# Where two heads' output halves are joined: one PSUM copy by ACT, and the shift and the adds in two steps on GpSimd

## What was changed

For the pairs 0 to 6 the second head's bank is copied whole to `o_cross` by one ACT instruction, which waits for GpSimd's add of the first head's halves. GpSimd adds the first head's low half right after its shift, later shifts the second head's high part to partitions 64 to 127 of `o_main`, and adds the low part there. The last pair keeps the old form. GpSimd's step also waits for its own mixing once (`mixed`, 2).

```diff
--- before.py
+++ after.py
@@ -225,6 +225,8 @@
         widened = sem("widened")
         inv_copied = sem("inv_copied")
         shifted = sem("shifted")
+        low_summed = sem("low_summed")
+        high_shifted = sem("high_shifted")
         x_summed = sem("x_summed")
         x_parts = sem("x_parts")
         tail_ready = sem("tail_ready")
@@ -594,10 +596,25 @@
                                         ALU.mult).then_inc(shifted, 1)
                 pool.wait_ge(shifted, 2 * p + c + 1)
 
-            def add_parts(p, c):
+            def add_low(p, c):
+
+                nc.gpsimd.tensor_tensor(o_main[0:64, c], o_main[0:64, c], o_cross[0:64, c],
+                                        ALU.add).then_inc(low_summed, 1)
+                pool.wait_ge(low_summed, 2 * p + c + 1)
+
+            def add_parts(p, c, last=False):
 
                 pool.wait_ge(ot_copied, 4 * p + 3 + c)
-                nc.gpsimd.tensor_tensor(o_main[:, c], o_main[:, c], o_cross[:, c], ALU.add).then_inc(x_summed, 1)
+                if last:
+                    nc.gpsimd.tensor_tensor(o_main[:, c], o_main[:, c], o_cross[:, c], ALU.add).then_inc(x_summed, 1)
+                    return
+                pool.wait_ge(widened, 4 * p + 3 + c)
+                nc.gpsimd.tensor_tensor(o_main[64:128, c], o_cross[0:64, c], ones[0:64, :].to_broadcast([64, HALF]),
+                                        ALU.mult).then_inc(high_shifted, 1)
+                pool.wait_ge(high_shifted, 2 * p + c + 1)
+                nc.gpsimd.tensor_tensor(o_main[64:128, c], o_main[64:128, c], o_cross[64:128, c],
+                                        ALU.add).then_inc(x_summed, 1)
+                pool.wait_ge(x_summed, 2 * p + c + 1)
 
             def scale_x(p, c):
 
@@ -635,6 +652,7 @@
                     pool.wait_ge(v_done[0], PAIRS)
                     mix_block_0(0)
                     mix_block_0(1)
+                    pool.wait_ge(mixed, 2)
                 if not first:
                     add_parts(p - 1, 1)
                     scale_x(p - 1, 0)
@@ -661,6 +679,7 @@
                     pool.wait_ge(w_split, p + 1)
                 if not last:
                     shift_low(p, 0)
+                    add_low(p, 0)
                 widen(p, 1)
                 denominator(p, 3)
                 if not last:
@@ -669,8 +688,10 @@
                 else:
                     pool.wait_ge(den_done, 4 * p + 4)
                 shift_low(p, 1)
+                if not last:
+                    add_low(p, 1)
                 widen(p, 2)
-                add_parts(p, 0)
+                add_parts(p, 0, last)
                 if not last:
                     denominator(p + 1, 0)
                 widen(p, 3)
@@ -682,7 +703,7 @@
             with pool.Fori(1, PAIRS - 1) as p:
                 step(p)
             step(PAIRS - 1, last=True)
-            add_parts(PAIRS - 1, 1)
+            add_parts(PAIRS - 1, 1, True)
             split_b_weights(PAIRS - 1, base + 3 * (PAIRS - 1) + 2)
 
             pool.wait_ge(const_dma, CONST_DMAS)
@@ -1096,12 +1117,15 @@
                 to(inv_rows[:, t * P:(t + 1) * P],
                    bank(ring_bank("weights", m))[:, HALF:HALF + P]).then_inc(inv_copied, 1)
 
-            def copy_parts(g, p, h, c):
+            def copy_parts(g, p, h, c, last=False):
 
                 act.wait_ge(av_done, 6 * (g + 1))
                 if h == 0:
                     wait(act, x_parts, parts_of_x(p - 1, c, 2))
                     to(o_main[:, c], bank(OTB, HALF)).then_inc(ot_copied, 1)
+                elif not last:
+                    act.wait_ge(low_summed, 2 * p + c + 1)
+                    to(o_cross[:, c], bank(OTB, HALF)).then_inc(ot_copied, 1)
                 else:
                     act.wait_ge(shifted, 2 * p + c + 1)
                     to(o_cross[64:128, c], bank(OTB, HALF)[0:64])
@@ -1157,7 +1181,7 @@
                         copy_inverse(p, m)
                     weights_high(p, m)
                     if kt == LAG - 1 and not (first and u == 0):
-                        copy_parts(4 * p + u - 1, p + (u - 1) // 4, (u - 1) // 2 % 2, (u - 1) % 2)
+                        copy_parts(4 * p + u - 1, p + (u - 1) // 4, (u - 1) // 2 % 2, (u - 1) % 2, end)
                     use = EXTRA.get(m)
                     if use and has(use, first, last):
                         kind, i = use
@@ -1174,7 +1198,7 @@
                 round_(p)
             round_(PAIRS - 1, last=True)
             round_(PAIRS, last=True, end=True)
-            copy_parts(4 * PAIRS - 1, PAIRS - 1, 1, 1)
+            copy_parts(4 * PAIRS - 1, PAIRS - 1, 1, 1, True)
 
 
             def copy_g(j):
```

## What the kernel has to compute

```python
mask = q_bucket[:, :, :, None] == k_bucket[:, :, None, :]
scores = np.where(mask, scale * q @ k.T, -1e9)      # 2 batches, 8 heads, 768 rows, head size 64
attn = np.exp(scores - max)
attn = attn / (attn.sum(-1) + 1e-9)
x = attn @ v                                         # the stage of the change; (2, 768, 512)
k = np.maximum(xk @ w_k, 0); v = k * k @ w_v         # xk, xr: x mixed with the row before it
x = sigmoid(xr @ w_r) * v
u = x + (x.T @ U @ V).T
out = u + np.maximum(u @ w_ch1, 0) @ w_ch2
```

## The kernel as it stood

| | |
|---|---|
| time, median of 3 | 726.2 us (726.13 to 727.55) |
| the profiled execution | 725.75 us, its span 724.0 us |
| busy over the span: PE, DVE, ACT, POOL | 706.6, 386.9, 335.2, 202.8 us |
| steady stretch 158 to 189 us: PE, DVE, ACT, POOL busy of 31.00 us | 30.07, 27.38, 26.19, 17.24 us |
| granted clock of that stretch | 1.00 |
| ACT copies to `o_main` (x32) and `o_cross` (x16), median of one | 476 and 470 ns |

### One profiled run, no edit

The page is one execution under the profiler, slowest core; times in us unless marked ns, Lnnn a source line. Parts: engine busy times, 40 slices in busy tenths (PEclk is TensorE's granted clock), DMA queues, the critical chain, the costliest instruction groups (busy, mean ns, idle before and its releaser), DMA issues.

```text
span 724.0 us, 12443 instructions
## 1 busy us (share of the span) xinstructions
PE 706.6 (98%) x3908; PEld 632.4 (87%) x3908; DVE 386.9 (53%) x692; ACT 335.2 (46%) x737; POOL 202.8 (28%) x252
## 2 busy tenths in 40 slices
PE   7899999999999999999999999999999999999998
PEld 6788888889888888888888888888989998989887
DVE  5998898989889876464645744222311131112112
ACT  4797888879788963333433554141111111111110
POOL 2536474645647774000000364152000000000000
PEclk9999999999999999999999999999999999999999
DMA  8676858657574201000020042131200020001001
GB/s 184 147 166 143 201 123 197 141 139 172 136 181 104 68 0 34 1 2 5 0 63 1 21 147 77 54 103 41 104 1 0 1 87 0 0 0 44 1 0 45
DMA packets 59521, 53.10 MB, mean 73 GB/s; under 512 B 33888, under 2 KB 48736, under 8 KB 58528
## 3 DMA queue, kind: packets, MB, share of 16 engines
q1 hardware_dynamic: 57920, 52.29, 28.6%
q10 hardware_dynamic: 1568, 0.39, 0.3%
HBM read 23.57 MB, written 3.15 MB: 37 GB/s over the span
## 4 chain that ended last, share of the span: by engine, by line
PE 80%; DVE 7%; DMA 5%; issue 3%; ACT 2%; SPq 1%; POOL 1%; DVEq 0%; ACTq 0%; POOLq 0%
PE psum L713 74%; PE psum L729 5%; DMA chunks<-chunks 5%; DVE row_min L1326 3%; DVE chunks L1282 3%; ACT chunks L1069 1%; SPq L368 1%; PE psum L941 1%; DVE chunks L1290 1%; DVE in_bucket L1315 1%; DMA proj_in<-in_proj_dram 1%; ACT o_main L1069 1%; ACT chunks L1082 0%; PE psum L805 0%; ACT x L1116 0%
## 5 line engine op out<-in xcount | busy, mean ns | idle before, releaser
L713 PE MATMUL psum<-chunks 128*128 128x512 f32 (+2 forms) x1200 | 254.0, 359 | 2.0 <-ACT x L1116 1.9
L713 PEld LDWEIGHTS psum<-chunks 128*128 128x128 f32 x1200 | 210.7, 188 | 26.6 <-ACT x L1116 2.6
L1535 DVE SCALAR_TENSOR_TENSOR al<-psum,ah 128x384 fp32r<-128x384 f32 x64 | 35.7, 558 | 201.2 <-ACT ah L1260 201.2
L713 PE MATMUL psum<-uTh,chunks 128*128 128x384 f32 x512 | 141.6, 339 | 0.0
L1282 DVE TENSOR_TENSOR chunks<-psum,chunks 128x384 fp32r<-128x384 f32 x242 | 128.8, 549 | 20.5 <-ACT chunks L1069 18.3
L1260 ACT ACTIVATE ah<-psum 128x384 fp32r<-128x384 f32 x64 | 31.5, 492 | 221.6 <-PE psum L713 221.6
L713 PE MATMUL psum<-chunks,ah 128*128 128x512 f32 x384 | 121.9, 399 | 0.0
L522 POOL TENSOR_TENSOR chunks<-raw,chunks 128x512 f32 (+4 forms) x48 | 68.1, 1443 | 169.8 <-ACT chunks L1069 168.5
L713 PE MATMUL psum<-chunks,v_split 128*128 128x384 f32 x384 | 110.3, 369 | 2.5 <-ACT o_main L1069 0.9
L729 PE MATMUL psum<-ident,x 128*128 128x128 f32 x660 | 105.9, 274 | 3.5 <-DVE chunks L1282 2.6
L1069 ACT CAST chunks<-psum 128x384 fp32r<-128x384 f32 x192 | 92.2, 485 | 17.1 <-PE psum L729 15.9
(11 more groups left out here) (89 smaller groups left out, 589.8 us busy)
## 6 DMA issues: line engine op xcount, KB each, us to landing
chunks<-chunks SPq DMA_DIRECT2D x15, 576.0 KB, 4.7
raw<-in_moe_w_ch_dram SPq DMA_DIRECT2D x32, 256.0 KB, 2.8
chunks<-chunks SPq DMA_DIRECT2D x15, 384.0 KB, 6.5
vn<-in_v_dram SPq DMA_DIRECT2D x16, 192.0 KB, 4.0
out_dram<-res SPq DMA_DIRECT2D x12, 256.0 KB, 2.1
chunks<-chunks SPq DMA_DIRECT2D x15, 192.0 KB, 6.6
x<-in_q_dram SPq DMA_DIRECT2D x14, 192.0 KB, 2.9
chunks<-in_bucket SPq DMA_DIRECT2D x14, 192.0 KB, 3.8
```

The lines of the kernel that those rows point to most:

```text
L713: return nc.tensor.matmul(dst, a, b, start=start, stop=stop)
L1535: nc.vector.scalar_tensor_tensor(out=al[:, f % 2, :], in0=bank(f % 2, HALF), scalar=0.0, in1=ah[:, f % 2, :].bitcast(F32), op0=ALU.max, op ...
```

## Measured

Change in run time: +0.25%.

The changed kernel takes 727.77 us (median of 21 runs) where the kernel before takes 725.83 us (21 runs). The ratio is 1.0025, with a 95% interval of 1.0019 to 1.0031: about 1.9 us slower. The profiled execution took 727.47 us, its span is 725.7 us.

The account below looks back on a forecast made before the run. The prediction took attention to be bound by TensorE, busy 30.07 us of a steady 31 us. Its sum was 726.2 - 4.2 (copies saved) + 2.0 (last pair's step) = 724.0 us, range 721.0 to 726.8.

Parts of the forecast that it names:

- ACT's second copy is worth 0.6 us a pair.: Steady pairs: the copy saved at each half wins 0.3 us on TensorE, 0.6 us a pair, 4.2 us in all.
- forecast as 6.6 and 26 us: All of attention: 14 copies go, 6.6 us off ACT; GpSimd gets 1.8 us more per half, 26 us in all.
- the three waits of TensorE's weight loads: Behind the second head's two copies, weight loads stand idle 0.50 and 0.37 us (first half) and 0.43 us (second).
- the 476 ns given for a copy of all 128 partitions: ACT's copies: all 128 partitions take no longer than 64, by medians of 476 and 470 ns.
- In the steady pairs it mostly waits for ACT there, so I charge nothing.: Steady pairs: GpSimd's added shift and low add, 1.8 us per half, cost nothing because GpSimd mostly waits for ACT.
- The last pair's step, charged with 2.0 us.: Last pair's step: GpSimd finishes late, ACT stalls up to 3 us, transposed weights are delayed; 2.0 us charged.
- 1.9 us and up to 1 us more: Last pair's step: GpSimd later by 1.9 us (new shift and add), up to 1 us more (low adds before mixing).
- buffers hide part of it: Last pair's step: buffers of transposed weights hide part of ACT's stall of up to 3 us, leaving 2.0 us.
- The way named for a slower end: TensorE's gaps move to its next wait, winning 0.5 us; last stall whole at 3 us: 728.7 us; slower, chance 0.14.

## Afterwards

### Why the prediction was wrong

The main cause of the outcome: the change moved work from ACT to GpSimd in front of an instruction of GpSimd for which ACT then waits. GpSimd's join (`add_parts`, which completes the second half by a shift and an add) stands ahead of its scaling (`scale_x`, which multiplies the first half of the same pair by its inverse row sums in `inv_rows`), and ACT may overwrite these inverses only behind the scaling. That wait grew from 0.3 to 14.1 us over attention, part of it in place of waits for TensorE. It took two thirds of the gain in the steady pairs, and in the last pair's step, with 0.56 us that ACT waited for the mixing, it stopped TensorE for 3.21 us. With only the scaling moved ahead of the join, the wait fell to 0.8 us and the kernel took 722.19 us, 0.57% less than the kernel before, while the change as it stands is 0.25% slower. (VectorE takes a reciprocal of row sums four times a pair, 32 in all; the times of a pair and of attention's end below are read between their starts, a pair from the 5th to the 25th.)

**ACT's second copy is worth 0.6 us a pair.** Right in size, but not for the change as it was made. With the scaling first, a pair takes 30.78 us against 31.42 us before: 0.64 us. As made, a pair takes 31.21 us, a gain of 0.21 us. The work moved was sized well too: 7.4 us off ACT and 24.8 us more on GpSimd, forecast as 6.6 and 26 us. But that the gain came out so near is partly luck. One of the three waits of TensorE's weight loads that the prediction laid to the two copies, 0.50 us, did not move at all: it had ended at 173.00 us, before the second copy began at 173.02 us. And the 476 ns given for a copy of all 128 partitions is the median of a group in which half are of 64; the whole copies take 0.48 to 0.49 us, so the conclusion holds.

**"In the steady pairs it mostly waits for ACT there, so I charge nothing."** This is the first step that failed: GpSimd's added work, put at nothing, cost 0.43 us a pair. GpSimd does wait for ACT, 5.5 us, before the join; but from the end of ACT's copy on, the join and the scaling behind it are a chain, and idle time ahead of a chain does not shorten it. What counts is the slack at the chain's far end, and it can be measured from the start of ACT's second-half copy in a steady pair. Before, that start was at 181.84 us; the scaling ended 3.16 us later (183.98 plus 1.02 us), and ACT copied the next inverse 3.94 us later (185.78 us), when TensorE had it ready: 0.78 us of slack. With the change the scaling ends 3.99 us behind the copy's start (180.76 us to 183.73 plus 1.02), 0.83 us later: the join takes 1.30 us longer and starts 0.47 us sooner, for the copy saved. And with the scaling moved ahead of the join, and the wait for it gone (179.44 to 183.02 us), ACT could go on 3.58 us behind it, 0.36 us sooner. The slack of 0.78 us was eaten from both ends, and 0.41 us are missing, which comes close to the 0.43 us by which a pair of the changed kernel (31.21 us) is longer than one with the scaling first (30.78 us). The rest of ACT's 1.9 us wait it would have spent waiting for TensorE, 1.45 us there with the scaling first. Until the first such wait nothing is lost: from the 1st to the 5th reciprocal the changed kernel takes 30.53 us and the one with the scaling first 30.54 us, against 31.42 us before.

**The last pair's step, charged with 2.0 us.** The mechanism was right and named: the add behind the mixing starts without a wait, and ACT waits for the scaling. GpSimd's lateness was inside the forecast, 1.9 us and up to 1 us more: its scaling ended 2.2 us later than with pair 6 left in the old form, 1.2 us of it because the mixing came later. The charge was too small. ACT's wait for the scaling came to 2.73 us, near the stall of up to 3 us forecast, and it waited 0.56 us for the late mixing besides; but "buffers hide part of it" was false: in the kernel before, GpSimd made late by two extra instructions lengthened ACT's wait by 1.9 us and the stretch from the 25th to the 32nd reciprocal by 1.9 us. On top of it came a cost that the prediction did not have: behind the gap of 3.21 us TensorE ran at the lower clock. From the end of the gap to the second next group of score matmuls the changed kernel took 4.04 us (248.28 to 252.32 us), the kernel with the two extra instructions, whose gap was 2.04 us and whose clock stayed full, 2.79 us (250.12 to 252.91 us) for the same work: about 1.25 us. Between the two reciprocals around the gap (243.29 and 254.50 us) there are 11.21 us, 4.3 us more than the 6.90 us before; against the kernel before, the whole end of attention lost 3.64 us.

**The sum.** Forecast -4.2 + 2.0; measured, to the 25th and from the 25th reciprocal, -1.89 + 3.64. The way named for a slower end, a gain of 0.5 us and the last stall in full at 3 us, is close in its sum; but the reason it gives for the small gain, that TensorE's gaps move to its next wait, is not what the runs show, and it lacks the lower clock. The two losses come apart: with pair 6 left in the old form, the 31.21 us of a steady pair stayed, the end of attention took 48.34 us in place of 51.18 us, and the time was 724.82 us.

### What to carry to other kernels

When work moves to an engine that is idle most of the time, look past its idle time to what it does next: find the instruction behind the moved work that another engine waits for, and take the slack there, at both its ends, since the relieved engine will also come sooner. Then ask whether that instruction needs the moved work at all; here the scaling of the first half did not need the second half's join, and moving it ahead brought 722.19 us in place of 727.77 us. Without the change the same move brought nothing that could be measured (725.84 against 726.11 us). Look apart at the last turn of a loop, where other work may already have used up the slack.

### What the runs showed of the hardware

In the changed kernel a gap of 3.21 us in TensorE's work ended at 248.28 us; the granted clock was 1.00 until 248.60 us, 0.63 over 248.20 to 250.20 us, and 0.50, which is 1.2 GHz, over the next 1.80 us. A gap of 2.04 us at the same place, in the kernel before with GpSimd made late, was followed by 1.00, which is 2.4 GHz. The Trainium skill, in "TensorE: Matmul & The Clock Gate", section "What's actually happening", says that a gate lets through only part of the clock pulses according to how busy the engine has recently been, with these two levels. The trace agrees: 0.50 behind the long gap and 0.98 in the stretch from 252 to 256 us, once matmuls ran closely again. That the shorter gap always goes without the lower clock is not shown: of the six executions of its kernel two had a mean granted clock of 0.998 in place of 1.000, and took 728.54 and 729.01 us against 727.59 to 728.30 us. The changed kernel had 0.998 or less in all 21.

On GpSimd the number of partitions did not change the time. In the groups of instructions after the change the adds of 64 partitions have a mean near that of the scaling of 128 (and the add of 128 in the kernel before has 1014 ns):

```profile
L615 POOL TENSOR_TENSOR o_main<-o_main,o_cross 64x384 f32<-64x384 f32 x14 | 14.1, 1008 | 1.1
...
L628 POOL TENSOR_TENSOR xT<-o_main,inv_rows 128x384 f32 x12 | 12.2, 1014 | 0.0
L612 POOL TENSOR_TENSOR o_main<-o_cross,ones 64x384 f32<-64x384 f32 x14 | 11.5, 822 | 34.7 <-ACT o_cross L1090 33.8
```

So splitting one add of 128 partitions into two of 64 doubled its price, 1.0 us to 2.0 us. The Trainium skill, in "GPSIMD Engine Reference", section "2.1 Instruction dispatch", says that each of the engine's cores serves 16 partitions of its own in every instruction; the equal times of 64 and 128 partitions here agree with that.
